# First attention tiles: two tiles loaded already turned, u broadcast by DMA, seven wide dummy products at the start

### What is the reference?

```python
def _attn_ref(r, k, v, w, u):                 # (4, 8, 768, 48) each; w, u: (8, 48)
    for t in range(S):
        cur = np.einsum('bhd,bhe->bhde', u[None] * kt, vt)
        y[:, :, t] = np.einsum('bhd,bhde->bhe', rt, state + cur)
        state = w[None, :, :, None] * state + np.einsum('bhd,bhe->bhde', kt, vt)
    return y

def _moe_ref(x, w_in, w_out):                 # 3072 tokens, 384 -> 2048 -> 384
    h = np.maximum(x @ w_in, 0.0)
    return h * h @ w_out

def _moe2_ref(x, w_in, w_out, g_ln):          # 384 -> 1024 -> 384
    h = x @ w_in
    solu = h * softmax(h)
    return layernorm(solu) * g_ln @ w_out
```

### What was edited?

The third and fourth early tiles get r and k by DMA in the turned layout (`load_rk`) and lose their products with the identity; their gaps (partitions 48 to 63) are zeroed by a GpSimd memset of 32 partitions ahead of those loads, and the queue waits for it. The rows of all four tiles are still loaded, for `products`. u is broadcast to all partitions by one DMA. TensorE begins with 56 semaphore increments and seven 512-column dummy products, which read only the first 128 columns of a zeroed tile, and has five more dummies between early tiles. The turn of the first tile signals after r and again after k, and its scaling is done in two halves. The orders on VectorE, TensorE and ScalarE are rearranged.

```diff
-WARM_FIRST, WARM_WAITS = 2, (0, 0, 0, 0, 0, 0, 0)
+WARM_FIRST, WARM_WAITS = 7, (2, 1, 1, 1)
@@ def loaded
-                engine.wait_ge(ld_rkv[j], 16)
+                engine.wait_ge((ld_early_rk, ld_rkv)[what][j], (32, 16)[what])
@@ sync
             load_rows(0, 0)
             load_rows(1, 1)
+            sp.wait_ge(pool_ready, GAPS_ZEROED)
+            load_rk(2, 2)
             load_rows(2, 2)
             load_rows(3, 3)
             load_v(0)
+            load_rk(3, 3)
@@ gpsimd
-            nc.gpsimd.memset(f32(g_hi[:, 0]), 0.0).then_inc(warm_ready, 1)
-            pool.wait_ge(warm_ready, 1)
+            nc.gpsimd.memset(f32(g_hi[:, 0, 0:P]), 0.0).then_inc(warm_ready, 1)
+            nc.gpsimd.memset(f32(g_hi[:, 0, P:]), 0.0).then_inc(warm_ready, 1)
+            pool.wait_ge(warm_ready, 2)
...
             nc.gpsimd.memset(minus_half[:], -0.5).then_inc(pool_ready, 1)
+            pool.wait_ge(pool_ready, POOL_SETUP)
+            nc.gpsimd.memset(x2T_flat[32:HB, 0:2048], 0.0).then_inc(pool_ready, 1)
@@ products
-                    pool.wait_ge(pool_ready, POOL_SETUP)
-                    pool.wait_ge(u_ready, 1)
+                    pool.wait_ge(pool_ready, GAPS_ZEROED)
+                    pool.wait_ge(ld_u, 16)
@@ scalar
-            act.dma_start(u_all[0:1], u_row.partition_broadcast(1)).then_inc(ld_u, 16)
-            act.wait_ge(u_spread, 1)
-            nc.scalar.activation(u_all[:], ps[:, 3, 0:DM], ACT.Copy).then_inc(u_ready, 1)
+            act.dma_start(u_all[:], u_row.partition_broadcast(P)).then_inc(ld_u, 16)
...
             diagonal(0)
+            diagonal(1)
+            mixed(0)
+            mixed(1)
             k_decays()
-            mixed(0)
-            diagonal(1)
-            mixed(1)
             diagonal(2)
@@ vector
+            def scale_first(a):
+                if a == 0:
+                    dve.wait_ge(k_decayT_ready, 2)
+                dve.wait_ge(early_turned, a + 1)
+                last = nc.vector.tensor_tensor(rk_of(0, 0)[0:KR, a], ps[0:KR, a], flat_decay[:, a], ALU.mult)
+                if a:
+                    last.then_inc(rkT_scaled, 1)
+
             def scale(j):
...
+                if j < 2:
+                    dve.wait_ge(early_turned, 2 * j + 2)
+                    source = ps[0:KR, 2 * j:2 * j + 2]
+                else:
+                    loaded(dve, 0, j, j)
+                    source = rk_of(j, j)[0:KR]
+                nc.vector.tensor_tensor(rk_of(j, j)[0:KR], source, flat_decay, ALU.mult).then_inc(rkT_scaled, 1)
...
-            scale(0)
+            scale_first(0)
...
             sum_ruk(0, 0)
+            scale_first(1)
+            sum_ruk(1, 1)
             scale(1)
-            sum_ruk(1, 1)
+            mask(0, 0)
             scale(2)
-            mask(0, 0)
             sum_ruk(2, 2)
+            mask(1, 1)
             scale(3)
-            mask(1, 1)
-            link(nc.vector.tensor_tensor(w_chunk[:], ...))
             sum_ruk(3, 3)
             mask(2, 2)
             mask(3, 3)
@@ tensor
-                    nc.tensor.matmul(ps[:, bank], g_hi[:, 0, 0:P], g_hi[:, 0], start=True, stop=True)
+                    nc.tensor.matmul(ps[:, bank].rearrange("p (a n) -> p a n", n=P), g_hi[:, 0, 0:P],
+                                     g_hi[:, 0:1, 0:P].to_broadcast([P, BLOCKS, P]), start=True, stop=True)
...
+            for _ in range(56):
+                pe.sem_inc(program_begun, 1)
             pe.wait_ge(warm_ready, 1)
-            for _ in range(WARM_FIRST):
-                nc.tensor.matmul(ps[:, 4, 0:512], g_hi[:, 0, 0:P], g_hi[:, 0, 0:512], start=True, stop=True)
-            pe.wait_ge(init_dve, 2)
-            pe.wait_ge(ld_u, 16)
-            nc.tensor.matmul(ps[:, 3, 0:DM], relu[0:1, 0:P], u_all[0:1], start=True, stop=True).then_inc(u_spread, 1)
+            warm(4, WARM_FIRST)
             pe.wait_ge(pool_ready, POOL_SETUP)
             early_turn(0)
-            warm(4, WARM_WAITS[0])
-            pe.wait_ge(u_ready, 1)
             early_turn(1)
             scores(0, 0)
+            scores(1, 1)
+            pe.wait_ge(k_decayT_ready, 2)
             ...  (the transposes of decay)
-            early_turn(2)
-            warm(0, WARM_WAITS[1])
-            scores(1, 1)
-            pe.wait_ge(k_decay_ready, 2)
-            early_turn(3)
-            warm(6, WARM_WAITS[2])
-            scores(2, 2)
-            early_outputs(0)
-            warm(6, WARM_WAITS[3])
-            scores(3, 3)
-            early_outputs(1)
-            update_early(0)
-            warm(0, WARM_WAITS[4])
+            early_outputs(0)
+            warm(3, WARM_WAITS[0])
+            pe.wait_ge(k_decay_ready, 2)
+            scores(2, 2)
+            early_outputs(1)
+            scores(3, 3)
+            update_early(0)
+            warm(0, WARM_WAITS[1])
             early_outputs(2)
-            warm(0, WARM_WAITS[5])
+            warm(0, WARM_WAITS[2])
             early_outputs(3)
-            warm(0, WARM_WAITS[6])
+            warm(0, WARM_WAITS[3])
             block_of(0, True, True)
```

More of the change, by code:

```diff
@@ L53 @@
 EPS_SUM, EPS_VAR = 1e-9, 1e-6
-WARM_FIRST, WARM_WAITS = 2, (0, 0, 0, 0, 0, 0, 0)
-POOL_SETUP = 5
-POWERS_DONE, SETUP = 11, 13
+WARM_FIRST, WARM_WAITS = 7, (2, 1, 1, 1)
+POOL_SETUP, GAPS_ZEROED = 5, 6
+POWERS_DONE, SETUP = 10, 12
 SMALL = 7
@@ L222, in early_bank @@
             return (5, 1, 4, 2)[j]
-        def turned_bank(j):
-            return 2 if j else 0
         def added_by(chunk):
@@ L247, in build @@
         LN_BANK, OUT_BANKS, H2_BANKS = 2, [4, 7], [0, 5]
-        warm_ready = sem("warm_ready")
+        warm_ready, program_begun = sem("warm_ready"), sem("program_begun")
         ld_w, ld_u, ld_g = sem("ld_w"), sem("ld_u"), sem("ld_g")
         ld_rk = [sem(f"ld_rk{i}") for i in range(2)]
+        ld_early_rk = [None, None] + [sem(f"ld_early_rk{i}") for i in range(2, J)]
         ld_rkv = [sem(f"ld_rkv{i}") for i in range(J)]
@@ L256, in build @@
         ld_w2 = [sem(f"ld_w2_{i}") for i in range(7)]
-        u_spread, u_ready = sem("u_spread"), sem("u_ready")
         init_dve = sem("init_dve")
@@ L338, in load_rk @@
                                  rk[bass.ds(i, 1), half].rearrange("a d n -> (a d) n")).then_inc(
-                                     ld_rk[j % 2], 16)
+                                     ld_early_rk[j] if early(i) else ld_rk[j % 2], 16)
             def load_rows(i, j):
@@ L769, in _ @@
             link(nc.vector.memset(w_col[:], 1.0))
-            link(nc.vector.memset(relu[0:1, 0:P], 1.0))
             link(nc.vector.memset(powers[:, :, 0:1], 1.0))
@@ L783, in _ @@
             link(nc.vector.tensor_copy(decay[:, 0, :, 0:HALF], down[:, :, HALF:0:-1]))
-            def scale(j):
[L786 to L791, removed]
+            link(nc.vector.tensor_tensor(w_chunk[:], up[:, :, HALF:HALF + 1].to_broadcast([P, PAIRS, 2]),
+                                         up[:, :, 0:HALF:HALF // 2], ALU.mult))
+            assert count[0] == SETUP + 1, count
+            flat_decay = decay[0:KR].rearrange("p a q n -> p a (q n)")
+            def scale_first(a):
[5 more added lines that the diff above has]
+                    last.then_inc(rkT_scaled, 1)
+            def scale(j):
+                if j < 2:
[5 more added lines that the diff above has]
+                nc.vector.tensor_tensor(rk_of(j, j)[0:KR], source, flat_decay, ALU.mult).then_inc(rkT_scaled, 1)
             def sum_ruk(i, j):
@@ L1017, in _ @@
             sum_ruk(0, 0)
+            scale_first(1)
+            sum_ruk(1, 1)
             scale(1)
-            sum_ruk(1, 1)
+            mask(0, 0)
             scale(2)
-            mask(0, 0)
             sum_ruk(2, 2)
+            mask(1, 1)
             scale(3)
-            mask(1, 1)
-            link(nc.vector.tensor_tensor(w_chunk[:], up[:, :, HALF:HALF + 1].to_broadcast([P, PAIRS, 2]),
-                                         up[:, :, 0:HALF:HALF // 2], ALU.mult))
-            assert count[0] == SETUP + 1, count
             sum_ruk(3, 3)
@@ L1127, in early_turn @@
                 pe.wait_ge(ld_rkv[j], 16)
-                if j > 1:
-                    pe.wait_ge(rkT_scaled, j)
                 for a in range(2):
@@ L1133, in early_turn @@
                             first, n = a * DM + (2 * q + half) * D, D if half else HB
-                            last = nc.tensor.matmul(ps[half * HB:half * HB + n, turned_bank(j) + a, q * C:(q + 1) * C],
+                            last = nc.tensor.matmul(ps[half * HB:half * HB + n, 2 * j + a, q * C:(q + 1) * C],
                                                     rows[:, first:first + n], ident[:], start=True, stop=True,
                                                     skip_group_check=True)
-                last.then_inc(early_turned, 1)
+                    last.then_inc(early_turned, 1)
             def early_outputs(j):
```

### Where does the old version spend its time?

One profiled execution on the slowest core, in us unless ns is written; L12 is line 12 of the kernel. 1 busy time (PEld: TensorE's weight loads), 2 busy tenths in 40 slices (PEclk: granted clock), 3 DMA queues, 4 the chain that ended last, 5 costly groups with the idle time before them and its releaser, 6 DMA issues.

```text
span 666.5 us, 15112 instructions
## 1 busy us (share of the span) xinstructions
PE 660.4 (99%) x5722; PEld 561.9 (84%) x5722; DVE 424.5 (64%) x764; ACT 278.2 (42%) x449; POOL 191.5 (29%) x173
## 2 busy tenths in 40 slices
PE   8999999999999999999999999999999999999998
PEld 7788878888888888888888888888899999999998
DVE  5987765455545453554544444567788888888873
ACT  5644434232432333322423243444455555555552
POOL 6844550333304430333224000001123333222210
PEclk9999999999999999999999999999999999999999
DMA  7446630233223330234023020120244444444431
GB/s 239 143 120 194 187 97 2 84 85 105 63 60 93 94 83 0 83 108 112 29 72 96 26 88 0 56 72 32 88 157 151 150 156 163 157 150 151 150 121 47
DMA packets 45834, 67.69 MB, mean 102 GB/s; under 512 B 4833, under 2 KB 35042, under 8 KB 45794
## 3 DMA queue, kind: packets, MB, share of 16 engines
q1 hardware_dynamic: 44000, 62.41, 30.3%
q10 hardware_dynamic: 1794, 4.72, 2.4%
HBM read 46.93 MB, written 20.19 MB: 101 GB/s over the span
## 4 chain that ended last, share of the span: by engine, by line
PE 98%; DVE 1%; issue 0%; DMA 0%; ACT 0%; SPq 0%; DVEq 0%
PE ps L1067 19%; PE ps L1069 18%; PE ps L1068 18%; PE ps L1270 15%; PE ps L1317 10%; PE ps L1323 5%; PE ps L1058 2%; PE ps L1062 2%; PE ps L1059 2%; PE ps L1103 2%; PE ps L1191 1%; PE ps L1092 1%; PE ps L1134 1%; PE ps L1184 1%; DMA rkv<-tok 0%
## 5 line engine op out<-in xcount | busy, mean ns | idle before, releaser
L900 DVE SCALAR_TENSOR_TENSOR ps<-ps,relus 128x512 f32<-128x512 f32 x96 | 67.1, 698 | 176.9 <-ACT relus L649 176.9
L649 ACT ACTIVATE relus<-ps 128x512 f32<-128x512 f32 x96 | 57.4, 598 | 238.7 <-PE ps L1069 235.1
L499 POOL TENSOR_TENSOR rkT<-rkT,decay 112x512 f32<-112x512 f32 x40 | 53.8, 1367 | 221.9 <-DMA rkT<-rk 221.4
L1067 PE MATMUL ps<-xT_hi,win_hi 128*128 128x512 f32 x270 | 105.2, 389 | 0.0
L1068 PE MATMUL ps<-xT_lo,win_hi 128*128 128x512 f32 x270 | 105.0, 389 | 0.0
L1069 PE MATMUL ps<-xT_hi,win_lo 128*128 128x512 f32 x270 | 105.0, 389 | 0.0
L1067 PE MATMUL ps<-g_hi,wout_hi 128*128 128x512 f32 x252 | 100.7, 399 | 0.1
L1069 PE MATMUL ps<-g_hi,wout_lo 128*128 128x512 f32 x252 | 98.2, 390 | 0.0
L1068 PE MATMUL ps<-g_lo,wout_hi 128*128 128x512 f32 x252 | 98.1, 389 | 0.0
L1270 PE MATMUL ps<-win_hi,xs 128*128 128x512 f32 x288 | 81.3, 391 | 0.0
L534 POOL TENSOR_TENSOR xs<-x2T,xs 128x384 fp32r<-128x384 f32 x24 | 24.4, 1018 | 165.4 <-ACT xs L694 165.4
(11 more groups left out here) (200 smaller groups left out, 1130.4 us busy)
## 6 DMA issues: line engine op xcount, KB each, us to landing
rkv<-tok SPq DMA_DIRECT2D x20, 576.0 KB, 5.2
ln_turned<-rkT SPq DMA_DIRECT2D x22, 512.0 KB, 2.7
rkT<-rk SPq DMA_DIRECT2D x40, 192.0 KB, 3.4
xT_hi<-ln_turned SPq DMA_DIRECT2D x44, 128.0 KB, 2.6
xT_lo<-ln_turned SPq DMA_DIRECT2D x44, 128.0 KB, 2.6
out<-rkv SPq DMA_DIRECT2D x24, 192.0 KB, 2.5
x_heads<-y_heads SPq DMA_DIRECT2D x40, 96.0 KB, 4.1
xT<-x_heads SPq DMA_DIRECT2D x20, 192.0 KB, 2.4
```

The lines of the kernel that those rows point to most:

```text
L499: last = nc.gpsimd.tensor_tensor(mine, mine, decay[0:KR, a, :, HALF // 2:HALF // 2 + HALF].unsqueeze(2).to_broadcast([KR, PAIRS, 2, HALF]) ...
L649: nc.scalar.activation(relu, ps[:, HB0 + f % 2], ACT.Relu).then_inc(relu_done, 1)
L900: nc.vector.scalar_tensor_tensor(out=square, in0=square, scalar=0.0, in1=relu, op0=ALU.max, op1=ALU.mult).then_inc(square_done, 1)
L1067: nc.tensor.matmul(out_ap, w_hi, x_hi, start=first, stop=False)
```

### How fast was the old version?

| | |
|---|---|
| time, median of 3 runs | 669.4 us (667.57 to 669.96) |
| the profiled execution: its own time, its span | 668.24 us, 666.5 us |
| TensorE products (PE) busy | 660.4 us, 99% of the span |
| TensorE weight loads (PEld) busy | 561.9 us, 84% |
| VectorE (DVE) busy | 424.5 us, 64% |
| ScalarE (ACT) busy | 278.2 us, 42% |
| GpSimd (POOL) busy | 191.5 us, 29% |
| the chain that ended last, by engine | PE 98%, DVE 1% |

### Faster or slower?

The kernel now needs 0.56% more time.

The changed kernel takes 672.46 us (median of 6 runs, 672.1 to 672.59), the kernel before 668.95 us (6 runs, 667.57 to 669.96): a ratio of 1.0056, 95% interval 1.0044 to 1.0067. It is 3.5 us slower. Its profiled execution took 672.48 us and has a span of 670.7 us, against 666.5 before.

What follows compares the result with a forecast made beforehand. With two tiles' turns (3.9 us) off the TensorE-VectorE chain, VectorE was to limit: last mask near 20.4 instead of 23.65 us, some 3.3 us, taken as 3.6 for mild contention, giving 665.8 us, between 663.8 and 668.2.

Steps and rivals of the forecast that it cites:

- its case for a slower kernel: Head of TensorE's program: increments and dummies outlast the first rows' arrival, pace drops again; about 5 us cost, 671 us; chance 0.03.
- a pace that drops again in the first block: TensorE, into the first block: new idle gaps drop its pace again, part of the slower case of 671 us.
- Whatever the early tiles save should arrive whole at the end.: After the first feed-forward product, at 25.59 us: TensorE is busy nearly without a gap, so early savings reach the end.
- The saving of 3.6 us: Early tiles: last mask near 20.4 instead of 23.65 us, some 3.3 us, a little more if contention is mild.
- The first turn: TensorE, first two tiles: 64 products taking 5.46 us, at about half pace, would run at the later pace.
- the later pace: TensorE's pace in turning the third tile: 32 products in 1.92 us.
- The first mask: VectorE: mask at about 10.9 us instead of 15.75, 4.8 us earlier.
- GpSimd's first product: GpSimd: begins at about 4.7 us instead of 5.22, behind its new memset and the broadcast.
- The two scalings out of SBUF: VectorE: two scalings read SBUF beside a working GpSimd; 1 us added for both.
- The last mask: VectorE: ends near 20.4 us instead of 23.65.

### Why was the prediction wrong?

**The main cause.** The 56 semaphore increments at the head of TensorE's program start one every 154 ns, so they hold TensorE from 1.0 to 9.57 us. The first rows could be turned near 5.5 to 5.7 us, as kernels without increments show, but seven dummies of 3.3 us in all still follow the increments, and the turn starts at 12.83 us. The first feed-forward product then starts at 30.60 us, instead of 25.59 before. With the increments and four of the seven dummies replaced by 16 tiny products that fill the same number of instructions, it started at 24.44, and the kernel took 666.32 us against 669.32 before; with 28 instead of 56 increments it took 668.91.

**The step that failed.** The prediction gave the increments no term in its sum; measured, they cost 6.2 us at the first feed-forward product (30.60 against 24.44). It named them only in its case for a slower kernel ("the 56 increments and seven dummies hold TensorE past the arrival of the first rows"), forecast 671 us for that, and gave it 3 chances in 100. No row shown before had the pace of increments in a row, and an unknown price times 56 was taken as nothing. That 671 us lies close to the measured 672.46 is in part luck: it sets 5 us lost against 3.6 saved, where 6.2 were lost and 1.15 saved, and its other half, a pace that drops again in the first block, did not come. The products of the first block stand in the same order at the same spacing, 5.01 us later throughout.

**"Whatever the early tiles save should arrive whole at the end."** It held, within 0.8 us, while the program's loop stood at a good place. The 5.0 us lost at the first feed-forward product came out as 4.2 us of span, since the rest of the program took 640.1 us instead of 640.9, and as 3.5 us of median time, since the profiled execution of the kernel before (668.24 us) was 0.7 us faster than its median. It failed where the loop was shifted: with the increments taken out and nothing put in their place the first feed-forward product came 1.17 us early, and the kernel took 681.42 us, because behind each of two jumps back TensorE stopped twice for about 2 us and worked at the 1.2 GHz level for some 7 us around the first jump and 3 us around the second. The increments cost time at the head, but taking them away without replacing their number costs more.

**The saving of 3.6 us.** Without the hold, 1.15 us of it are there at the first feed-forward product (24.44 against 25.59). The kernel with tiny products shows the pieces, on VectorE and then on GpSimd:

```profile
2.94 1.53 DVE L774 COPY xT<-w_col 128x8 f32<-128x8 f32 x1
...
9.20 0.69 DVE L794 TENSOR_TENSOR rkT<-ps,decay 112x512 f32<-112x512 f32 x1
...
10.86 0.54 DVE L809 TENSOR_REDUCE ruk<-x2T 128x8 f32<-128x384 f32 x1
...
12.45 1.36 DVE L832 COPY_PREDICATED attn<-causal,ps 128x512 f32<-128x512 int32 x2
13.71 1.66 DVE L805 TENSOR_TENSOR x2T<-x2T,decay 112x1024 f32<-112x1024 f32 x1
...
17.01 2.07 DVE L805 TENSOR_TENSOR x2T<-x2T,decay 112x1024 f32<-112x1024 f32 x1
...
20.98 1.39 DVE L832 COPY_PREDICATED attn<-causal,ps 128x512 f32<-128x512 int32 x2 [0.16 <-POOL attn L479]
```

```profile
2.65 1.80 POOL L458 MEMSET x2T<- 32x2048 f32 x1
5.97 1.06 POOL L469 TENSOR_TENSOR x2T<-rkv,u_all 128x384 f32<-128x384 f32 x1 [1.53 <-DMA u_all<-u_row]
...
9.21 1.00 POOL L471 TENSOR_TENSOR x2T<-x2T,rkv 128x384 f32<-128x384 f32 x1
```

- *The first turn* did run at the later pace, 3.70 us for 64 products instead of 5.46. (These 5.46 us against 1.92 for 32 are seven tenths of the later pace, not the half that the prediction read.) It gained nothing, since the scores then waited 1.58 us for VectorE; without increments and with all seven wide dummies the turn took 5.55 us, and the first feed-forward product started at 24.42 all the same.
- *The first mask* came at 12.45 us, not at the forecast 10.9. GpSimd's first product began at 5.97 us, when u had landed, not at the forecast 4.7. The second tile's product was ready at 10.21 us (9.21 + 1.00), and VectorE began its sum at 10.86. So, by an estimate from these rows, VectorE's own lateness is worth about 0.65 of the 1.55 us, and the late u the most of the rest.
- *VectorE was late* by its setup, for which the prediction had no term. Four small instructions took 1.53, 0.98, 1.05 and 0.85 us beside GpSimd's new memset and its products, where they had taken 0.17, 0.29, 0.29 and 0.16 before: 3.5 us more. That GpSimd's work slows these four is read from their overlap in the trace; no run took the memset away. The first two of them in the kernel before:

```profile
2.97 0.17 DVE L775 COPY xT<-w_col 128x8 f32<-128x8 f32 x1
...
4.88 0.29 DVE L782 COPY decay<-xT 128x256 f32<-128x256 f32 x1
```

- *The two scalings out of SBUF* took 1.66 and 2.07 us against 1.23, so 1.3 us more, near the 1 us forecast. The last mask ended at 22.37 us (20.98 + 1.39), against 23.65 before and the forecast 20.4 (its terms add up to 20.5).

**The forecast time.** 666.32 us, with the place kept and the increments gone, is near the forecast 665.8, but not for its reasons alone. Of the 3.0 us between the medians, 1.15 come from the early tiles. Another 0.8 come behind the first feed-forward product (640.1 us against 640.9): 0.31 and 0.25 of them are gaps of TensorE ahead of 90.77 and 149.53 us in the kernel before, which the changed kernel does not have; why stays open. The rest, 1.0 us, is what the profiled execution of the kernel before lies below its median of those runs (668.24 against 669.32).

### What carries over to other kernels?

Instructions that do no work are not free: look for their starts in the trace, not at their recorded durations, and multiply before you leave them out of a sum. When a change adds or removes instructions ahead of a loop, compare the packets of the instruction queue before and after: where their number grew here, from 28 to 46, the loop was fetched again in every pass, and 28 instructions more or less ahead of it decided that. Padding for the place did no harm here where the engine waited anyway, as dummies ahead of the first rows; as increments that outlasted the arrival of the rows it cost 6.2 us.

### What did the runs show of the hardware?

- A semaphore increment alone on TensorE's queue is recorded with 51 ns, but 56 in a row start 154 ns apart (1.0 to 9.5 us), and the first product follows the last; 28 keep the same pace (1.0 to 5.2 us).
- A loop of TensorE of 1,677 instructions ran its second and third pass without any fetch of instructions, or fetched them again in each (28 or 46 packets of 16 KB in all), by its place in the program. Each jump back into it then cost stops of 1.7 to 2.2 us, one or two of them.
- The Trainium skill, "Runtime: NRT & Kernel Launch", section "Instruction fetch mechanics", says that TensorE holds 2,048 instructions, refilled in blocks of 16 KiB or 256 instructions, and that a taken branch out of the current window of two such blocks waits for a fetch. The packets of 16 KB and the stops agree with it; the window of two does not, since four of the six kernels jumped back over 1,677 instructions without a stop or a packet, and here the measurement decides. An estimate by that section of the Trainium skill: 1,677 instructions lie in seven or in eight of its blocks, by their place, and eight would fill the 2,048 and leave no room for the one fetched ahead. The counts to the loop's head (those of the table less 1,677), modulo 256, are 29, 226 and 198 where nothing was fetched again, and 170 and 85 where it was, which fits one stretch of good places; where its ends lie was not tried.
- Without the increments TensorE stopped for 2.14 and 1.94 us with three products between, and the granted clock fell to 0.50 (1.2 GHz) inside the second stop, at about 180.0 us; it came back at about 186.8 us, with products running without a gap since 180.9. In the kernel before with the 56 increments it was at 0.50 from about 186.2 to 189.6 us behind one stop of 2.02 us, and stayed at 1.00 behind one of 1.74.
- At the start of the program the profile's page shows a granted clock of 1.00, but the trace of the changed kernel holds no record of the clock before 14.9 us. Its seven 512-column dummies take 3.33 us, the spacing of 0.43 us that such products have in the stretch at 0.50.
- A copy of 8 columns on VectorE took 1.54 us beside a GpSimd memset of 32 partitions by 2,048 columns (2.66 to 4.46 us), and 0.17 without it.
